# Twenty groups of down products, four at a time on the two halves of TensorE's array

## The diff under test

For the 12 groups of the last expert slice, and for 8 of the last 12 of the kernel, four groups are taken together. Each matmul over 128 rows becomes two over 64 rows (`upper`, rows 0 to 63, and `lower`, rows 64 to 127). While one group uses the upper half of the array, its neighbour, with another bank, uses the lower; halfway they swap. The order is: first halves of groups g and g+1 (12 matmuls), first halves of g+2 and g+3, second halves of g and g+1, second halves of g+2 and g+3. A second half waits until the first halves of its pair are done (`half_done`). Before a pair begins, both its banks must have been added (`acc_done`). The same sums are computed, in another order; the adds are unchanged.

```diff
+            def group_term(g, j, rows):
+                Q, at = divmod(g, GR)
+                c, s = BLOCKS[at // KT], Q % 2
+                ds = slice(at % KT * P, (at % KT + 1) * P)
+                u, i = divmod(j, 3)
+                high, low = hh[rows, 2 * c + u, :], hl[rows, 2 * c + u, :]
+                if Q < NQ:
+                    return split3((d_h[s][rows, u, ds], d_l[s][rows, u, ds]), (high, low))[i]
+                return split3((high[:, ds], low[:, ds]), (d_h[s][rows, u, :], d_l[s][rows, u, :]))[i]
+
+            upper, lower = slice(0, D), slice(D, P)
+            pairs_begun = [0]
+
+            def pair_begun(g):
+                Q, at = divmod(g, GR)
+                pe.wait_ge(wd_lo, Q + 1)
+                pe.wait_ge(h_lo, hidden_at(Q, BLOCKS[at // KT]))
+                pe.wait_ge(acc_done, g + 2 - GB)
+                for j in range(6):
+                    x, y = group_term(g, j, upper)
+                    mm(group_bank(g), x, y, start=j == 0, stop=False)
+                    x, y = group_term(g + 1, j, lower)
+                    last = mm(group_bank(g + 1), x, y, start=j == 0, stop=False)
+                last.then_inc(half_done, 1)
+                pairs_begun[0] += 1
+
+            def pair_ended(g, begun):
+                pe.wait_ge(half_done, begun)
+                for j in range(6):
+                    x, y = group_term(g, j, lower)
+                    one = mm(group_bank(g), x, y, start=False, stop=j == 5)
+                    x, y = group_term(g + 1, j, upper)
+                    two = mm(group_bank(g + 1), x, y, start=False, stop=j == 5)
+                one.then_inc(group_done, 1)
+                two.then_inc(group_done, 1)
+
+            def four_groups(g):
+                pair_begun(g)
+                pair_begun(g + 2)
+                pair_ended(g, pairs_begun[0] - 1)
+                pair_ended(g + 2, pairs_begun[0])
...
-            groups(NQ - 1, range(GR))
+            for at in range(0, GR, 4):
+                four_groups(GR * (NQ - 1) + at)
...
-            groups(NQ + FG - 1, range(GR - 1))
+            for at in range(0, GR - 4, 4):
+                four_groups(GR * (NQ + FG - 1) + at)
+            groups(NQ + FG - 1, range(GR - 4, GR - 1))
```

More of the change, by code:

```diff
@@ L260, in attention_moe_projection @@
         wd_hi, wd_lo = sem("wd_hi"), sem("wd_lo")
-        piece_done = sem("piece_done")
+        piece_done, half_done = sem("piece_done"), sem("half_done")
         v1_ready, u2_ready, u3_ready = sem("v1_ready"), sem("u2_ready"), sem("u3_ready")
```

## The program it belongs to

```python
x = attention(q, k, v, lam)                      # 1536 tokens x 512, decayed linear attention
out = 0
for e in range(4):                               # mixture of experts
    h = maximum(x @ moe_w1[e], 0)                # 512 -> 1024
    out += p[:, e:e+1] * (h @ moe_w2[e])         # 1024 -> 512, the "down" product
x = out
a, b = x @ w1, x @ w2                            # 512 -> 1024
return ((a * b) @ w3) @ w_out                    # the kernel folds w3 @ w_out into one down product
```

## Where the time went without the edit

| | |
|---|---|
| time, median of 3 (lowest to highest) | 787.34 us (787.14 to 787.91) |
| profiled execution: time, span | 788.1 us, 786.3 us |
| TensorE (PE) busy, share of the span | 776.8 us, 99% |
| VectorE (DVE), GpSimd (POOL), ScalarE (ACT) busy | 434.4, 430.7, 208.0 us |
| chain that ended last, by engine | PE 94%, DVE 4% |
| granted TensorE clock, mean | 1.0 |
| down products (line 1303) on the chain | 41% of the span |

### One profiled run, no edit

How to read it: one execution, slowest core, us unless ns; L and a number is a source line. 1 busy time by engine, 2 the same in 40 slices (tenths; PEclk the granted TensorE clock), 3 DMA queues, 4 the chain that set the end, 5 groups by cost and what they waited for, 6 DMA issues and landing times.

```text
span 786.3 us, 10140 instructions
## 1 busy us (share of the span) xinstructions
PE 776.8 (99%) x3934; PEld 642.1 (82%) x3934; DVE 434.4 (55%) x639; ACT 208.0 (26%) x292; POOL 430.7 (55%) x381
## 2 busy tenths in 40 slices
PE   9999999999999999999999999999998999999998
PEld 7888888888888888888888888888886788888887
DVE  6547874554554545445535445455479544636356
ACT  7432331221122212212222222122234222223110
POOL 8825485656557546565665475656667443342400
PEclk9999999999999999999999999999999999999999
DMA  9987211011110010310100111101000200100004
GB/s 328 329 291 235 79 57 54 0 54 55 41 53 28 28 54 1 93 55 0 54 28 27 54 41 55 53 1 53 29 26 3 78 23 5 54 27 1 0 1 161
DMA packets 26591, 51.31 MB, mean 65 GB/s; under 512 B 3112, under 2 KB 9008, under 8 KB 26544
## 3 DMA queue, kind: packets, MB, share of 16 engines
q1 hardware_dynamic: 26384, 50.64, 19.2%
q10 hardware_dynamic: 160, 0.02, 0.0%
HBM read 45.38 MB, written 5.28 MB: 64 GB/s over the span
## 4 chain that ended last, share of the span: by engine, by line
PE 94%; DVE 4%; issue 1%; POOL 1%; ACT 0%; ACTq 0%; DVEq 0%
PE banks L1303 41%; PE banks L1276 28%; PE banks L1286 15%; PE banks L1187 5%; PE banks L1199 1%; PE banks L1233 1%; PE banks L1223 1%; PE banks L1241 1%; DVE xs_l L804 0%; PE banks L1249 0%; DVE probs L862 0%; DVE qs L872 0%; PE banks L1164 0%; DVE acc L1005 0%; POOL w_l L516 0%
## 5 line engine op out<-in xcount | busy, mean ns | idle before, releaser
L1005 DVE TENSOR_TENSOR acc<-banks,acc 128x512 f32<-128x512 f32 x215 | 147.1, 690 | 148.3 <-PE banks L1303 135.5
L516 POOL TENSOR_TENSOR hl<-ring,hh 128x512 fp32r<-128x512 f32 x96 | 138.0, 1451 | 161.2 <-ACT hh L623 161.2
L623 ACT ACTIVATE hh<-ring 128x512 fp32r<-128x512 f32 x120 | 75.8, 632 | 404.1 <-DVE ring L981 345.3
L516 POOL TENSOR_TENSOR w_l<-up_raw,w_h 128x1024 fp32r<-128x1024 f32 x43 | 103.5, 2406 | 91.7 <-ACT w_h L623 91.7
L1303 PE MATMUL banks<-hh,d_h 128*128 128x512 f32 x384 | 149.4, 389 | 0.0
L1303 PE MATMUL banks<-hl,d_h 128*128 128x512 f32 x384 | 149.4, 389 | 0.0
L1303 PE MATMUL banks<-hh,d_l 128*128 128x512 f32 x384 | 149.4, 389 | 0.0
L1276 PE MATMUL banks<-xs_h,w_h 128*128 128x512 f32 x336 | 131.2, 391 | 3.9 <-DVE u L962 3.2
L1276 PE MATMUL banks<-xs_l,w_h 128*128 128x512 f32 x336 | 130.8, 389 | 0.0
L1276 PE MATMUL banks<-xs_h,w_l 128*128 128x512 f32 x336 | 130.8, 389 | 0.0
L1303 PEld LDWEIGHTS banks<-hh,d_l 128*128 128x128 f32 x384 | 72.1, 188 | 15.0
(11 more groups left out here) (133 smaller groups left out, 973.3 us busy)
## 6 DMA issues: line engine op xcount, KB each, us to landing
dn_raw<-in_moe_w SPq DMA_DIRECT2D x16, 512.0 KB, 3.3
up_raw<-in_moe_w SPq DMA_DIRECT2D x14, 512.0 KB, 3.3
w_raw<-in_w3T SPq DMA_DIRECT2D x16, 256.0 KB, 7.4
up_raw<-in_w SPq DMA_DIRECT2D x8, 512.0 KB, 3.3
pb<-route_scratch SPq DMA_DIRECT2D x12, 256.0 KB, 3.5
out<-acc SPq DMA_DIRECT2D x11, 256.0 KB, 2.1
wo_raw<-in_w_out SPq DMA_DIRECT2D x8, 256.0 KB, 6.9
chunk_w<-in_kT SPq DMA_DIRECT2D x8, 256.0 KB, 4.6
```

Source lines behind the costliest of these rows:

```text
L516: return tt(dst, whole, high.bitcast(F32), ALU.subtract)
L623: return nc.scalar.activation(dst, src, ACT.Copy)
L1005: tt(cols, group_bank(g), cols, ALU.add).then_inc(acc_done, 1)
```

## On the chip

Change in run time: +0.64%.

The kernel takes 792.27 us (median of 4, 792.21 to 792.55), against 787.62 us for the kernel before on the same chip: a ratio on record of 1.0064, with a 95% interval of 1.0052 to 1.0077 (the two medians alone give 1.0059). By the medians it is 4.65 us slower, beyond the 0.2% that the prediction set as its bound.

What follows compares the result with a forecast made beforehand. TensorE was taken to bound the kernel almost everywhere. 787.3 + 4.0 (later sum) + 0.3 (last slice) + about 0.3 (changes between full and half array) = 791.9 us, range 788.6 to 795.5.

Steps and rivals of the forecast that it cites:

- Its main step: Last expert slice: groups ending four at a time delay VectorE's sum by 4 us, and nearly all of this reaches the end.
- Do the halves stream side by side?: Down products on TensorE: halves overlap, a pair costs 0.227 us like one full product; stream unchanged, give or take 1 us.
- the rival without overlap: Down products on TensorE: halves do not overlap, 120 times 0.227 us is added, 815 us; chance 6%.
- the rival in which a pair falls to 0.213 us: Down products: each half hides its weight load behind the other's stream, 786 us; faster by over 0.2% got 0.07.
- The late row of adds: VectorE, last expert slice: adds and low parts (5.5 us) end at 592.9, not 590.8; the sum starts 4 us later.
- Waits for banks: TensorE, last expert slice: waits 0.9 us for group 5's add, 1.3 for group 7's, 0.3 at the first boundary.
- Changes between full and half array, and the last slice: TensorE: about 0.3 us for changing between full and half array, about 0.3 us for the last slice's group ends.

## Review

### Why the prediction was right

The prediction was 791.9 us, slower by 4.6; the kernel measured 792.27, slower by 4.65. Its main step holds. Two of its sizes were off by about 0.5 us each, against each other; that the sum came within 0.4 us is in part luck.

**Main cause.** The groups of down products no longer end one every 1.36 us but four within 1.36 us. VectorE, which adds them, idles 2.5, 3.2 and 2.1 us in the last expert slice and then has a row of adds, low parts and sums on the way to the operands that the next products need. Its sum at line 913 starts 21.65 us after the slice's first product instead of 18.14. VectorE has no gap behind it, and the product of TensorE that waits for the end of its row starts the same 3.51 us later. Both the late adds of groups 4 to 7 and the late end of the last four groups count: with only the first eight groups of that slice in fours the kernel lost 2.5 us, with only the last four 1.3. With the same order and ends but every product on the full array, the kernel still measured 790.64 us against 787.4: 3.2 of the 4.65 us (by its interval 2.1 to 4.1) need no half product at all. With the expert slice alone in fours it was 790.8 us, and the last slice alone cost 0.7 us.

**Do the halves stream side by side? Right.** The prediction read it from the attention's score products, 64 rows at 0.061 us apart. In the kernel after, both halves start within 0.01 us and a pair takes 0.22 to 0.23 us, as one full product did. So 240 half products cost what 120 full ones cost; the 27 us of the rival without overlap did not come, nor the gain of the rival in which a pair falls to 0.213 us.

**The late row of adds. Right, and slightly oversized.** The prediction put the first add of the second four near 587.3 us (587.29 measured, in a slice that began 0.38 us earlier), the end of the low parts at 592.9 (592.67) and the shift of the sum at 4.0 us (3.51). More than the difference lies in the sum ahead of it (line 905), which it took over at the 2.26 us of before: it ran in 1.29 us. Before, GpSimd's low parts ran beside it from start to end (588.91 to 595.41); after, they ended at 596.31, just behind its start at 596.10.

**Waits for banks. Right, and near in size.** Forecast were 0.9 and 1.3 us before the last four groups and 0.3 us at the boundary ahead. The starts of TensorE there came 1.12, 1.17 and 0.50 us apart instead of 0.23, so 0.9, 0.9 and 0.3, and the slice took 2.74 us longer where 2.6 were forecast. As the prediction had it, these waits lie on the path: VectorE had ended its low parts at 592.67 and stood idle 2.11 us, until TensorE, held up at 591.73, had ended groups 8 and 9. Moving VectorE's four low parts behind the adds removed the two long waits, and yet the kernel took 793.84 us: the low parts then ran beside GpSimd at 1.70 us each, VectorE became the later of the two engines, and the sum of line 913 started 23.38 us after the slice's first product. What the waits alone cost, no run shows.

**Changes between full and half array, and the last slice. Undersized by nearly half.** The prediction gave 0.3 us to the changes and 0.3 us to the last slice, 0.6 together; about 1.05 us were measured, which with the 3.51 us of the sum's shift make 4.56 of the 4.65. The last slice alone grew by 0.85 us, in which lie its boundary between fours (0.50 us between starts instead of 0.23, the 0.3 us forecast) and its way back to the full array; in each of the two stretches one start comes 0.1 us late on the way into halves. A change shows as a start after 0.31 or 0.32 us and a next one after 0.33 or 0.34, where 0.23 is the pitch: some 0.2 us, four times. The Trainium skill, TensorEngine Tiling (Array Packing), section Tiling Modes, says that changing the tiling mode drains the engine; the trace agrees, with those 0.2 us as the price here. Taking all half products out, with the order kept, gave back 1.4 us as the difference of the two losses (4.65 less 3.24; their intervals just touch), and in the traces 0.61 us in the expert slice, 0.67 in the last one and 0.1 on the way into each. I cannot separate the mode changes fully from the fact that the two groups of a pair end together rather than one product apart.

**What stays open.** Whether fours would pay elsewhere, where VectorE has slack behind the groups, was not tried, and no run takes the bank waits away while the low parts stay fast.

### What to carry to other kernels

Splitting a product that fills the array into halves that run side by side gave no throughput here (a pair every 0.22 to 0.23 us, a full product every 0.227); look instead at what it does to the times at which results leave. The engine that takes results wants them at even distances: a block order that ends four results together makes it idle first and late afterwards, and where it has no slack behind the block, all of that reaches the end. A wait at a buffer may lie on the path and its removal still cost time: here the work that was moved to remove it landed beside another engine's work and became the later of the two. Look at where the moved work lands.

### What I had not expected of the hardware

Work moved by a few microseconds ran at a third of its speed. VectorE's low parts of 128x512 start 0.60 us apart with GpSimd idle and took 1.70 us each beside GpSimd's own 128x512 low parts, which had four in 6.36 us. The Trainium skill, SBUF — State Buffer, section SBUF: two separate sides, says that VectorE and GpSimd share one pair of ports as an exclusive lock, and that an operation of VectorE with two inputs in SBUF needs it against one of GpSimd that reads SBUF, as these low parts do; the trace agrees, 0.60 against 1.70 us.

TensorE's clock fell behind a wait. In the run with the adds ahead of the low parts, TensorE idled 2.31 us for the operand of line 804, and soon after its products came at half speed; granted clock per stretch (PEclk) is the first number behind the five engines.

```profile
core 0: us, PE busy (x) PEld busy (x) DVE busy (x) ACT busy (x) POOL busy (x), PEclk, DMA share, GB/s
...
596.90:598.00 1.10, 1.06 (x4) 0.96 (x5) 1.09 (x2) 0.00 (x0) 0.00 (x0) 0.86 0.00 0
598.00:601.00 3.00, 3.00 (x8) 2.32 (x8) 2.94 (x4) 1.06 (x1) 0.58 (x1) 0.50 0.00 0
601.00:604.00 3.00, 3.00 (x14) 2.39 (x14) 2.97 (x2) 1.78 (x3) 2.95 (x2) 0.98 0.00 0
```

From 598 to 601 us it ran at 0.50, the level of 1.2 GHz, with products 0.43 us apart instead of 0.23, and was back at 0.98 in the next stretch. It cost little there, since VectorE was behind anyway: TensorE still waited 0.7 us for it at the next piece. The run with the first eight groups in fours showed the same behind a wait of 2.11 us (granted clock 0.53 from 602.6 to 606.2 us); there the next wait for VectorE shrank from 1.6 to 0.2 us, so it cost little too. The kernel with the whole change has no such stretch behind its expert slice: the granted clock is 1.00 from 597 to 611 us.
